# Up products of both layers by seven half-sized block products in place of eight, in four phases

**Trace summary.** How to read it: one execution, slowest core, us unless ns; L and a number is a source line. 1 busy time by engine, 2 the same in 40 slices (tenths; PEclk the granted TensorE clock), 3 DMA queues, 4 the chain that set the end, 5 groups by cost and what they waited for, 6 DMA issues and landing times.

```text
span 1115.9 us, 18776 instructions
## 1 busy us (share of the span) xinstructions
PE 1099.6 (99%) x6560; PEld 1029.4 (92%) x6560; DVE 541.4 (49%) x1312; ACT 428.3 (38%) x1087; POOL 215.9 (19%) x361
## 2 busy tenths in 40 slices
PE   6999999999999999999999999999999999999998
PEld 5888888889999999999999999999999999999997
DVE  7888888896852212122122256553433334343333
ACT  5999999983212212112122121232323223232222
POOL 6677777784001001001010000000000000000000
PEclk9999999999999999999999999999999999999999
DMA  6455555566432002020020034300101010010000
GB/s 157 123 142 135 130 138 136 140 178 188 127 95 85 1 10 76 1 87 1 1 85 1 1 113 132 115 19 1 57 1 57 1 41 16 0 56 0 29 1 29
DMA packets 107741, 75.46 MB, mean 68 GB/s; under 512 B 60768, under 2 KB 93536, under 8 KB 107680
## 3 DMA queue, kind: packets, MB, share of 16 engines
q1 hardware_dynamic: 107680, 74.62, 23.6%
HBM read 55.65 MB, written 18.95 MB: 67 GB/s over the span
## 4 chain that ended last, share of the span: by engine, by line
PE 97%; DVE 1%; SPq 1%; issue 1%; ACT 0%; DMA 0%; POOL 0%; DVEq 0%
PE ps L1133 20%; PE ps L1135 19%; PE ps L1134 19%; PE ps L1205 18%; PE ps L1060 6%; PE ps L1044 5%; PE ps L998 3%; PE ps L1019 2%; PE ps L1020 2%; PE ps L1001 1%; PE ps L1021 1%; PE ps L1027 1%; PE ps L1028 1%; SPq L326 0%; PE ps L1029 0%
## 5 line engine op out<-in xcount | busy, mean ns | idle before, releaser
L1205 PE MATMUL ps<-weights,hid 128*128 128x512 f32 x864 | 213.5, 391 | 0.7 <-DVE hid L767 0.7
L1205 PEld LDWEIGHTS ps<-weights,hid 128*128 128x128 f32 x864 | 160.7, 188 | 28.9 <-DVE hid L767 1.1
L1133 PE MATMUL ps<-acts_odd,weights 128*128 128x384 f32 x480 | 161.6, 337 | 0.8 <-issue 0.8
L1134 PE MATMUL ps<-acts_odd,weights 128*128 128x384 f32 x480 | 161.5, 336 | 0.0
L1133 PE MATMUL ps<-acts,weights 128*128 128x384 f32 x480 | 161.0, 335 | 0.4 <-DVE acts L767 0.4
L1135 PE MATMUL ps<-acts_odd,weights 128*128 128x384 f32 x480 | 161.4, 336 | 0.0
L1135 PE MATMUL ps<-acts,weights 128*128 128x384 f32 x480 | 161.0, 335 | 0.0
L1134 PE MATMUL ps<-acts,weights 128*128 128x384 f32 x480 | 160.7, 335 | 0.0
L916 DVE TENSOR_TENSOR probs<-ps,probs 128x384 f32<-128x384 f32 x72 | 40.1, 557 | 245.4 <-PE ps L1135 245.4
L767 DVE TENSOR_TENSOR hid<-probs,hid 128x384 fp32r<-128x384 f32 x168 | 94.1, 560 | 97.5 <-ACT hid L727 55.7
L933 DVE TENSOR_SCALAR probs<-probs 128x384 f32<-128x384 f32 x96 | 34.5, 360 | 179.6 <-ACT probs L725 179.6
(11 more groups left out here) (88 smaller groups left out, 1864.7 us busy)
## 6 DMA issues: line engine op xcount, KB each, us to landing
late<-cum_scratch SPq DMA_DIRECT2D x32, 288.0 KB, 3.4
x_scratch<-late SPq DMA_DIRECT2D x64, 144.0 KB, 2.4
stage<-in_moe_w_out_dram SPq DMA_DIRECT2D x28, 256.0 KB, 3.4
xraw<-x_scratch SPq DMA_DIRECT2D x6, 768.0 KB, 5.4
y_scratch<-probs SPq DMA_DIRECT2D x6, 768.0 KB, 4.2
xraw<-y_scratch SPq DMA_DIRECT2D x6, 768.0 KB, 5.5
raw<-in_q_dram SPq DMA_DIRECT2D x32, 128.0 KB, 2.4
raw<-in_k_dram SPq DMA_DIRECT2D x32, 128.0 KB, 2.5
```

The costliest lines, as they stand in the source:

```text
L1133: nc.tensor.matmul(o, w(0), x(0), start=start, stop=False)
L1134: nc.tensor.matmul(o, w(0), x(1), start=False, stop=False)
L1205: last = nc.tensor.matmul(o, hid[:, r, a, m * P:(m + 1) * P], weights[:, at:at + DM], start=u == 0 and a + w_lo == 0, stop=u == U2 - 1 and ...
```

**Timings so far.**

- time, median of 3 runs: 1118.45 us (1118.42 to 1118.86)
- profiled execution: span 1115.9 us, 18776 instructions
- PE (TensorE matmul) busy: 1099.6 us (99%), 6560 matmuls
- DVE (VectorE) busy: 541.4 us (49%)
- ACT (ScalarE) busy: 428.3 us (38%)
- POOL (GpSimd) busy: 215.9 us (19%)
- DMA: 75.46 MB, mean 68 GB/s

**Computes.**

```python
def _attn_ref(q, k, v, f):
    B, H, S, D = q.shape
    scores = (1.0 / np.sqrt(D)) * np.matmul(q, k.transpose(0, 1, 3, 2))
    cum = np.cumsum(np.log(np.clip(f, 0.0001, 1.0)), axis=-1)
    decay = cum[:, :, :, None] - cum[:, :, None, :]
    causal = np.triu(np.ones((S, S), dtype=bool), k=1)
    scores = np.where(causal, -1e9, scores + decay)
    attn = np.exp(scores - np.max(scores, axis=-1, keepdims=True))
    attn = attn / (np.sum(attn, axis=-1, keepdims=True) + 1e-09)
    return np.matmul(attn, v)

def _moe_ref(x, w_gate, w_val, w_out):
    return (1.0 / (1.0 + np.exp(-(x @ w_gate))) * (x @ w_val)) @ w_out

def _moe2_ref(x, w_in, w_out):
    h = x @ w_in
    return np.where(h > 0.0, h, np.exp(np.minimum(h, 0.0)) - 1.0) @ w_out

# reference: attention -> (2304, 512) tokens -> _moe_ref -> _moe2_ref
```

**Patch.** The gate, value and second-layer input products are computed by Strassen's scheme. A set k is one product of 256 hidden features by 768 tokens (two halves of 384) over 512 input features (two halves of 256): seven block products M1 to M7 replace eight. The sums of operand blocks are made in float32 and then cut into two parts: those of the weights on GpSimd (w_sums), those of the activations on GpSimd (x_sums) and VectorE. M7 and M6 are accumulated onto M4 and M1 in PSUM after ScalarE has copied these out (copies), and VectorE combines the products into four output blocks (blocks). The first layer has 36 such sets (gate and value in turn), the second 24. The work is in four phases: all sets of the first layer, all its down products, all sets of the second layer, all its down products. Hidden activations go to DRAM after an up phase and are loaded again for the down phase; the output of the first layer now stays in SBUF. The sums and cuts of the first operands are spread over the last attention steps.

```diff
+    GROUP = 2 * T
+    NG = TOK // GROUP
+    PR1 = U1 // 2
+    PR2 = U2 // 2
...
+        XI = {6: 0, 7: 1, 1: 2, 3: 3, 4: 4, 5: 5, 2: 6}
+        WI = {5: 0, 2: 1, 1: 2, 6: 3, 7: 4, 3: 5, 4: 6}
...
+        SETS1 = PR1 * NG * 2
+        SETS = SETS1 + PR2 * NG
...
+        def the_set(k):
+            if k < SETS1:
+                p, g, m = k // 6, k % 6 // 2, k % 2
+                return p, g, m, 2 * p + m
+            j, g = (k - SETS1) // NG, (k - SETS1) % NG
+            return j, g, None, N_IN2 + j
...
+        def long_bank(k, i):
+            return 2 * (k % 2) + (i == 1)
+        def ring_bank(k, i):
+            return 4 + (3 * k + (3, 2, 5).index(i)) % 4
+        ORDER = (4, 1, 3, 2, 5, 7, 6)
...
+            def store_h(k):
+                p, g, m, n = the_set(k)
+                sp.wait_ge(s_h, 4 * (p * NG + g) + 4)
+                sp.dma_start(h_v[:, 2 * p:2 * p + 2, g * GROUP:(g + 1) * GROUP],
+                             c1[:, :, :].rearrange("p (u i) t -> p u (i t)", u=2)).then_inc(s_hst, 16)
+            def load_h(t, q):
+                e = 3 * t + q
+                if e < 2:
+                    sp.wait_ge(s_xlo, 2 * NG)
+                if e >= 2:
+                    sp.wait_ge(s_hlo, 4 * (e - 1))
+                sp.wait_ge(s_hst, 16 * ((2 * q + 1) * NG + t // 2 + 1))
+                sp.dma_start(st1[:, e % 2], h_v[:, 4 * q:4 * q + 4, t * T:(t + 1) * T]).then_inc(s_st[e % 2], 16)
...
+            def w_sums(n):
+                slot = n % 2
+                pool.wait_ge(s_w[slot], 16 * (n // 2) + 16)
+                if n > 0:
+                    pool.wait_ge(s_whi, n)
+                    pool.wait_ge(s_wlo, n)
+                a = wst[:, slot, :].rearrange("p (k f) -> p k f", k=NK)
+                nc.gpsimd.tensor_tensor(wt[:, 0:2].rearrange("p u c f -> p c u f"),
+                                        a[:, 0:2, :].rearrange("p c (u f) -> p c u f", u=2),
+                                        a[:, 2:4, :].rearrange("p c (u f) -> p c u f", u=2), ALU.add)
+                nc.gpsimd.tensor_tensor(wt[:, 2], a[:, 0:2, 0:P], a[:, 2:4, P:2 * P], ALU.add)
+                nc.gpsimd.tensor_tensor(wt[:, 3], a[:, 0:2, P:2 * P], a[:, 0:2, 0:P], ALU.subtract)
+                nc.gpsimd.tensor_tensor(wt[:, 4], a[:, 2:4, 0:P], a[:, 2:4, P:2 * P], ALU.subtract
+                                        ).then_inc(s_wsum, 1)
...
+            def x_sums(g, c):
+                pool.wait_ge(s_xadd, 2 * g + c + 1)
+                b, x_s = x_raw[c][:, 0], x_sum[c]
+                nc.gpsimd.tensor_tensor(x_s[:, 0:2], b[:, :, 0:T], b[:, :, T:GROUP], ALU.add).then_inc(s_xs, 1)
+                nc.gpsimd.tensor_tensor(x_s[:, 2], b[:, 0, 0:T], b[:, 1, T:GROUP], ALU.add)
+                nc.gpsimd.tensor_tensor(x_s[:, 3], b[:, 0, T:GROUP], b[:, 1, T:GROUP], ALU.subtract)
+                pool.wait_ge(s_xs, 2 * g + c + 1)
+                nc.gpsimd.tensor_tensor(b[:, 1, 0:T], b[:, 1, 0:T], b[:, 0, 0:T], ALU.subtract
+                                        ).then_inc(s_xsum, 1)
...
+                if isinstance(s, int) and s == NH - 6:
+                    x_sums(0, 0)
+                if isinstance(s, int) and s == NH - 5:
+                    w_sums(0)
+                if isinstance(s, int) and s == NH - 4:
+                    x_sums(0, 1)
+                if isinstance(s, int) and s == NH - 2:
+                    w_sums(1)
+                if isinstance(s, int) and s == NH:
+                    x_sums(1, 0)
+                    x_sums(1, 1)
...
+            def gated(k):
+                p, g, m, n = the_set(k)
+                pool.wait_ge(s_sig, p * NG + g + 1)
+                for at, i in ((1, 2), (3, 1), (5, 0), (6, 3)):
+                    pool.wait_ge(s_c, 6 * k + at)
+                    nc.gpsimd.tensor_tensor(c1[:, i], c1[:, i], c0[:, i], ALU.mult).then_inc(s_h, 1)
...
+            for k in range(SETS1, SETS):
+                j, g, m, n = the_set(k)
+                if g == 2 and N_IN2 + j + 2 < N_OUT2:
+                    w_sums(N_IN2 + j + 2)
+                c = (c0, p3c)[k % 2]
+                pool.wait_ge(s_relu, k - SETS1 + 1)
+                pool.wait_ge(s_em, k - SETS1 + 1)
+                nc.gpsimd.tensor_tensor(c[:, :], c[:, :], p3e[:, :], ALU.add).then_inc(s_g2, 1)
...
+            def w_hi(n):
+                slot = n % 2
+                if n < N_OUT1 or N_IN2 <= n < N_OUT2:
+                    act.wait_ge(s_wsum, n + 1 if n < N_OUT1 else n - PR1 + 1)
+                    if n in (N_IN2 + 1, N_IN2 + 2):
+                        act.wait_ge(s_d, U1 * NT)
+                    elif n >= 3 and n != N_IN2:
+                        act.wait_ge(s_m, 7 * (last_set(n - 3) + 1))
+                    elif n == N_IN2:
+                        act.wait_ge(s_m, 7 * (last_set(N_OUT1 - 2) + 1))
+                    a = wst[:, slot, :].rearrange("p (k f) -> p k f", k=NK)
+                    d = combos(wc[:, w_slot(n)], P)[:, 0]
+                    nc.scalar.copy(d[:, 0:5], wt[:, :])
+                    nc.scalar.copy(d[:, 5], a[:, 0:2, 0:P])
+                    nc.scalar.copy(d[:, 6], a[:, 2:4, P:2 * P]).then_inc(s_whi, 1)
+                    return
...
+            def copies(k):
+                for at, (i, bank, free) in enumerate(((0, long_bank(k, 4), 1), (1, long_bank(k, 1), 4),
+                                                      (2, ring_bank(k, 3), 3))):
+                    act.wait_ge(s_m, 7 * k + at + 1)
+                    if k > 0:
+                        act.wait_ge(s_c, 6 * k - 6 + free)
+                    elif i == 0:
+                        act.wait_ge(s_klo, NH)
+                        act.wait_ge(s_vlo, NH)
+                    nc.scalar.copy(cs3[:, i], ps[:, bank, 0:T]).then_inc(s_copy, 1)
...
+                copies(k)
+                if k == 0:
+                    x_hi(1, 1)
+                if k == 2:
+                    x_hi(2, 0)
+                if k == 3:
+                    x_hi(2, 1)
+                if m == 0:
+                    act.wait_ge(s_c, 6 * k + 6)
+                    nc.scalar.activation(c0[:, :], c0[:, :], ACT.Sigmoid).then_inc(s_sig, 1)
...
+            for k in range(SETS1, SETS):
+                j, g, m, n = the_set(k)
+                copies(k)
+                if k == SETS1:
+                    y_hi(2, 1)
+                    y_hi(2, 0)
+                if k == SETS1 + 1:
+                    w_hi(N_IN2 + 1)
+                if g == 2 and j + 2 < PR2:
+                    w_hi(N_IN2 + j + 2)
+                act.wait_ge(s_c, 6 * k + 6)
+                if k == SETS1:
+                    act.wait_ge(s_hlo, U1 * NT)
                 else:
-                    act.wait_ge(s_yst, 16 * NT)
-                for m in (0, 2):
-                    act.wait_ge(s_down2, TS * U2 * t + TS * (U2 - 1) + m + 1)
-                    nc.scalar.copy(oev[:, m], ps[:, Y_BANK + m, 0:DM]).then_inc(s_oea, 1)
-            run_tiles(act, elu_tile)
+                    act.wait_ge(s_g2, k - SETS1)
+                c = (c0, p3c)[k % 2]
+                nc.scalar.activation(p3e, c[:, :], ACT.Exp).then_inc(s_e, 1)
+                act.wait_ge(s_e, k - SETS1 + 1)
+                nc.scalar.activation(c[:, :], c[:, :], ACT.Relu).then_inc(s_relu, 1)
+                if k >= SETS - 2:
+                    w_hi(N_OUT2 + k - SETS + 2)
...
+            def blocks(k, c):
+                m1, m4 = ps[:, long_bank(k, 1), 0:T], ps[:, long_bank(k, 4), 0:T]
+                m2, m5 = ps[:, ring_bank(k, 2), 0:T], ps[:, ring_bank(k, 5), 0:T]
+                dve.wait_ge(s_m, 7 * k + 4)
+                dve.wait_ge(s_copy, 3 * k + 3)
+                nc.vector.tensor_tensor(c[:, 2], m2, cs3[:, 0], ALU.add).then_inc(s_c, 1)
+                nc.vector.tensor_tensor(c[:, 3], cs3[:, 2], m2, ALU.subtract).then_inc(s_c, 1)
+                dve.wait_ge(s_m, 7 * k + 5)
+                nc.vector.tensor_tensor(c[:, 1], m5, cs3[:, 2], ALU.add).then_inc(s_c, 1)
+                nc.vector.tensor_tensor(c[:, 0], cs3[:, 1], m5, ALU.subtract).then_inc(s_c, 1)
+                dve.wait_ge(s_m, 7 * k + 6)
+                dve.wait_ge(s_c, 6 * k + 4)
+                nc.vector.tensor_tensor(c[:, 0], m4, c[:, 0], ALU.add).then_inc(s_c, 1)
+                dve.wait_ge(s_m, 7 * k + 7)
+                nc.vector.tensor_tensor(c[:, 3], m1, c[:, 3], ALU.add).then_inc(s_c, 1)
...
+                if k == 0:
+                    x_lo(1, 1)
+                if k == 1:
+                    x_add(2, 0)
+                if k == 2:
+                    x_add(2, 1)
+                    x_lo(2, 0)
+                if k == 3:
+                    x_lo(2, 1)
...
+            def products7(k):
+                p, g, m, n = the_set(k)
+                w = combos(wc[:, w_slot(n)], P)
+                x = combos((xc if k < SETS1 else yc)[g], T)
+                pe.wait_ge(s_wlo, n + 1)
+                if k < SETS1:
+                    pe.wait_ge(s_xlo, 2 * g + 2)
+                else:
```

(200 more changed lines are left out.)

767 lines of the change are left out of this document (372 added, 395 removed).

**Estimate beforehand.** TensorE was taken to bound the kernel (97% of the chain), with ScalarE's loop over it in the second layer. 1118 - 62 saved + 41 loop + 40 edges = 1137 us; predicted 1136, range 1100 to 1168.

**After the run.** The edit cost 6.3% of the run time.

| | before | after |
|---|---|---|
| time, median | 1118.43 us (4 runs) | 1188.31 us (4 runs, 1180.66 to 1196.59) |
| ratio after to before | | 1.0628, 95% interval 1.058 to 1.0676 |
| span of the profiled execution | 1115.9 us | 1194.8 us |
| PE (TensorE matmul) busy | 1099.6 us | 1075.3 us |
| matmuls | 6560 | 6200 |

The account below looks back on a forecast made before the run.

Parts of the forecast that it names:

- What is saved: TensorE's 384-column block products: 2,520 matmuls in place of 2,880, the 360 removed all on the critical path, -62 us.
- The loop over ScalarE in the second layer: Copies, wait for block additions, Exp and Relu take 7.7 us a set, over TensorE's 7.27; with weight-cast sets, +41 us.
- the six sets with a weight cast: Second layer, six of 24 sets: the cast waits for GpSimd's addition and weight sums, about 5 us longer each.
- entering the phase: Start of the second layer's up products: an edge estimated at 4 us.
- The edges: Late attention, its tail, set 4's late sums and entries to later phases: together +40 us.
- attention: Before the first block product: sums and casts cost some 10 us, the tail losing gate and value products 7; 17 us.
- the first up phase: First layer's up products: the third token group's sums arrive late for set 4, 8 us.
- the first down phase: First layer's down products: entering them costs 4 us.
- the last phase: Second layer's down products: Exp, Relu and casts come before the first product, 7 us.

**Why the forecast had the direction right and the size wrong.**

The kernel was forecast to take 1136 us, 1.6% more than before, within 1100 to 1168, and took 1188, 6.3% more.

- **What is saved: right.** 360 matmuls of 0.173 us, 62 us, left the path. In the first layer's up phase sets of 42 products run back to back at full clock for 200 us (1,156 in 200 us), as said.
- **The loop over ScalarE in the second layer: the mechanism right, one size not.** The loop was put at 7.7 us a set against 7.27 of products, and 5 us more in the six sets with a weight cast: 11 and 30 us, and 4 for entering the phase. The six long loops took 11.75 us against 7.38 for the others. With the GpSimd weight sums moved one set earlier, nothing else changed, all took 7.4 us, the phase 184 us in place of 212, and the kernel 1169 us: that term was 28 us. But an ordinary loop took only 7.38 us, some 2 us in all in place of 11, and the entry about 7 in place of 4. That the phase came to 38 us against 45 owes something to these two misses, which stand against each other. The prices behind it were rough too: 2.9 ns a column gives 4.45 us for the addition that was put at 4.3, which took 3.5; and a line through 492 and 586 ns gives 1.34 us for ScalarE's 1,536 columns, put at 1.45, which took 1.49.
- **The edges, put at +40 us: this step failed.** They took about 114 us: attention 40 (forecast 17), the first up phase 26 (8), the first down phase 23 (4), the last phase 25 (7).
- **What was missed in attention.** The added work was priced as busy time against the slack of each engine. But VectorE's operations with both inputs in SBUF and GpSimd's sums shut each other out: a 1,536-column addition that takes 1.74 us alone took 7.38 us beside them, and cut to two columns it still took 6.46 us; with GpSimd's sums cut too, it took 0.17 us. VectorE runs in order, so the row maxima behind it came late and TensorE waited 22.5 us for them in five stands. With both engines' added work left out these waits were 1.6 us, and the block products began at 274.5 us in place of 290 to 301. With one engine's alone left out the waits were 11.6 and 10.7 us, which is less sure, as four profiles of the same attention work have 14.4 to 24.6. The Trainium skill's page "SBUF — State Buffer" has this as a rule (section "Who interferes with whom"): GpSimd and VectorE share a pair of ports under an exclusive lock, and a VectorE instruction with two SBUF inputs contends with a GpSimd instruction that reads SBUF. By that rule, the trace agrees: VectorE's block additions with one input in PSUM stayed at 0.55 us beside GpSimd's gating of 318.1 to 323.6 us. The length is the trace's own: the two-column addition stood over a run of GpSimd instructions and not only one. The kernel before may have had a hint of it, the same 128x320 cut at 668 ns in one place and 497 in another.
- **What was missed at the turns of the phases.** One queue issues all of the kernel's transfers in order. In the first layer the store of the first pair of sets stood behind a weight load that waited for a cut, and VectorE stood for the store; at the end a store stood behind two loads of 768 KB and took 9.6 us where its median is 3.4. With the stores put first, the 13.8 us in which TensorE stood ahead of the fifth set fell to 7.6, and the way from the first block product to the first down product by 8.7 us, of which 1.7 came back behind it. The rest of these edges is sums, cuts and weights arriving one after another with no product to fill in: at the start of the last phase three weight loads alone take 15.4 us of the chain that ended last (5.37, 4.21 and 5.81 us between 987 and 1011 us). It was not taken apart further, and moving the first weight load of the last phase forward gained nothing there.
- **What the stands cost on top.** The granted clock was at its lower level (0.50, which is 1.2 of 2.4 GHz) around the long ones. These stretches of the changed kernel lie around a stand of 5.5 us (330.5 to 336.1) and one of 13.8 us (340.3 to 354.1). The products between the two followed each other at 0.32 us, not 0.17, and so did some 12 behind the second (the third row is a part of the first):

```profile
330.00:345.00 15.00, 4.73 (x15) 3.90 (x14) 6.84 (x6) 9.29 (x13) 6.01 (x4) 0.65 0.27 87
345.00:360.00 15.00, 5.89 (x23) 5.92 (x24) 8.39 (x9) 1.44 (x3) 9.71 (x8) 0.56 0.13 53
335.00:340.00 5.00, 3.93 (x12) 3.70 (x12) 4.37 (x6) 4.29 (x9) 1.01 (x1) 0.50 0.00 0
```

The main cause of the outcome: a saving of 62 us on TensorE was paid with about 152 us in which TensorE stood or ran at the lower clock (the kernel before has 11 us of this), since the sums, cuts and copies of the scheme made VectorE, GpSimd and ScalarE the path, and the turns of the phases left nothing to fill in. Two parts of it are shown by experiment, 28 us by GpSimd's order in the second layer and 16 to 27 us (depending on the execution that it is held against) by the added work in late attention. Together, taken off 1188 us, they would only bring it back to 1133 to 1144, or to 1153 if the falls in whole time are taken (19 and 16 us), still above the 1118 us of before. The 48 us of the two down phases and most of the 26 of the first up phase are told by traces alone, and 14 us of attention stay open.

**What to carry to other kernels.**

When a scheme takes work off the bound engine, price what it adds by the order in which each helper engine runs it, and not by free time: find the loop that passes through an in-order engine more than once. Beside GpSimd work, allow for VectorE's two-input SBUF operations taking up to the length of GpSimd's run. Splitting a fused pipeline into phases needs a price for every turn, with the sums, casts, weights and stores that meet there, and the lower clock around the long stands.

**What the runs showed of the hardware.**

- A VectorE addition of 2 columns took 6.46 us, over eight GpSimd instructions in a row and not only the one that was running; with GpSimd's sums left out it took 0.17 us. Where VectorE's cut of low parts ran through in 3.08 us, GpSimd's two scalings beside it took 4.42 us in place of 1.41. Where both had short two-input operations they took turns: 384 columns took 1.37 us on VectorE and 1.33 us on GpSimd, in place of 0.56 and 0.98. These are rows of the changed kernel at the start of the second layer:

```profile
763.33 1.37 DVE L1079 TENSOR_TENSOR xs<-yg 128x384 f32<-128x384 f32 x1
764.62 1.37 DVE L1080 TENSOR_TENSOR xs<-yg 128x384 f32<-128x384 f32 x1
...
764.25 1.33 POOL L647 TENSOR_TENSOR ysum<-yg 128x384 f32<-128x384 f32 x1
765.53 1.33 POOL L648 TENSOR_TENSOR ysum<-yg 128x384 f32<-128x384 f32 x1
```

- The kernel's time spread over 1180.7 to 1196.6 us in four runs, where the kernel before stays within 1115.9 to 1119.3 in all of its runs. Four profiles with the same attention work reached the first block product at 290.2, 295.2, 300.3 and 301.4 us. That these meetings of the two engines make the spread is likely and was not tested.
- The mean granted clock fell from 0.997 to 0.948 with TensorE busy 90% of the span in place of 99%.
